# Expert stage: ScalarE's second-layer weight casts move from the up phase to the down phase, and GpSimd makes those low parts last

**Trace summary.** The page is one execution under the profiler, slowest core; times in us unless marked ns, Lnnn a source line. Parts: engine busy times, 40 slices in busy tenths (PEclk is TensorE's granted clock), DMA queues, the critical chain, the costliest instruction groups (busy, mean ns, idle before and its releaser), DMA issues.

```text
span 1285.7 us, 24228 instructions
## 1 busy us (share of the span) xinstructions
PE 1239.1 (96%) x8520; PEld 1085.9 (84%) x8520; DVE 851.0 (66%) x1952; ACT 525.3 (41%) x1144; POOL 524.0 (41%) x433
## 2 busy tenths in 40 slices
PE   6999999999999999999999999999999999999998
PEld 5778787887887899797898898898898898898997
DVE  5999999999999427874544544644644644644643
ACT  4876666666667343221322322322321421422410
POOL 2765434424435344624614515515515515515500
PEclk9999999999999997999999999999999999999999
DMA  4874655646536641201011011011011011011001
GB/s 131 275 252 154 253 213 170 235 128 236 204 103 244 229 165 56 76 2 66 1 67 66 0 65 65 0 65 65 0 65 65 0 65 65 0 65 65 0 0 73
DMA packets 72933, 130.18 MB, mean 101 GB/s; under 512 B 42016, under 2 KB 42016, under 8 KB 63648
## 3 DMA queue, kind: packets, MB, share of 16 engines
q1 hardware_dynamic: 72864, 129.27, 28.5%
HBM read 110.12 MB, written 19.14 MB: 101 GB/s over the span
## 4 chain that ended last, share of the span: by engine, by line
PE 72%; DVE 19%; ACT 4%; issue 2%; SPq 1%; POOL 1%; DMA 1%; ACTq 0%; DVEq 0%
PE banks L458 22%; PE banks L460 21%; PE banks L459 21%; DVE stats L957 7%; DVE rest L968 6%; DVE parts_f L1107 2%; PE banks L526 2%; ACT wd_hi L812 2%; PE banks L493 1%; PE banks L502 1%; PE banks L604 1%; DVE g_f L1013 1%; PE banks L519 1%; DMA q_nat<-in_q_dram 1%; POOL g_lo L1251 1%
## 5 line engine op out<-in xcount | busy, mean ns | idle before, releaser
L458 PE MATMUL banks<-xo_lo,w_hi 128*128 128x288 f32 x896 | 269.6, 301 | 9.9 <-DVE parts_f L1107 6.3
L1256 POOL TENSOR_TENSOR wd_lo<-wd_raw,wd_hi 128x512 fp32r<-128x512 f32 x80 | 101.2, 1296 | 423.1 <-ACT wd_hi L812 416.3
L459 PE MATMUL banks<-xo_hi,w_lo 128*128 128x288 f32 x896 | 264.9, 296 | 0.0
L460 PE MATMUL banks<-xo_hi,w_hi 128*128 128x288 f32 x896 | 264.1, 295 | 0.0
L1186 DVE SCALAR_TENSOR_TENSOR x<-banks,plan_e,x 128x512 f32<-128x512 f32 x126 | 94.4, 749 | 209.0 <-PE banks L460 209.0
L458 PE MATMUL banks<-wd_lo,h_hi 128*128 128x512 f32 x576 | 227.6, 395 | 0.0
L460 PE MATMUL banks<-wd_hi,h_hi 128*128 128x512 f32 x576 | 227.3, 395 | 0.0
L459 PE MATMUL banks<-wd_hi,h_lo 128*128 128x512 f32 x576 | 227.3, 395 | 0.0
L1107 DVE TENSOR_TENSOR parts_f<-banks,parts_f 128x288 f32<-128x288 f32 x320 | 143.7, 454 | 88.4 <-PE banks L460 56.8
L458 PEld LDWEIGHTS banks<-xo_lo,w_hi 128*128 128x128 f32 x896 | 168.6, 188 | 18.6 <-DVE parts_f L1107 9.2
L904 ACT ACTIVATE h_hi<-parts_f 128x288 fp32r<-128x288 f32 x192 | 83.8, 445 | 240.2 <-DVE parts_f L1107 240.1
(11 more groups left out here) (108 smaller groups left out, 2285.7 us busy)
## 6 DMA issues: line engine op xcount, KB each, us to landing
wu_raw<-in_moe_w_dram SPq DMA_DIRECT2D x32, 512.0 KB, 4.0
wd_raw<-in_moe_w_dram SPq DMA_DIRECT2D x32, 512.0 KB, 6.2
wu_hi<-kept_up_hi SPq DMA_DIRECT2D x14, 1024.0 KB, 5.6
wu_lo<-kept_up_lo SPq DMA_DIRECT2D x14, 1024.0 KB, 8.4
wd_hi<-kept_down_hi SPq DMA_DIRECT2D x14, 1024.0 KB, 6.1
wd_lo<-kept_down_lo SPq DMA_DIRECT2D x14, 1024.0 KB, 8.3
q_nat<-in_q_dram SPq DMA_DIRECT2D x64, 72.0 KB, 2.1
wu_raw<-in_moe_w_in_dram SPq DMA_DIRECT2D x8, 512.0 KB, 5.3
```

Source lines behind the costliest of these rows:

```text
L458: pe.matmul(to, a_hi, b_lo, start=first, stop=False, skip_group_check=added)
L459: pe.matmul(to, a_lo, b_hi, start=False, stop=False, skip_group_check=added)
L460: return pe.matmul(to, a_hi, b_hi, start=False, stop=last, skip_group_check=added)
L1256: pool.tensor_tensor(w_lo[stream][:, slot, piece, :], raw[stream][:, piece, :], w_hi[stream][:, slot, piece, :].bitcast(F32), ALU.subtract ...
```

**Timings so far.**

| what | value |
|---|---|
| three runs, us | 1284.62, 1289.42, 1289.69 |
| span of the profiled execution, us | 1285.7 |
| TensorE matmul busy, us | 1239.1 (96%) |
| VectorE busy, us | 851.0 (66%) |
| ScalarE busy, us | 525.3 (41%) |
| GpSimd busy, us | 524.0 (41%) |
| mean granted TensorE clock | 0.993 |

**Reference program.**

```python
N, D, E, F = (1152, 512, 8, 1024)
for e in range(E):
    h = np.maximum(x @ w1[e], 0.0)       # up
    ye = h @ w2[e]                       # down
    out += P[:, e:e + 1] * ye            # P: the normalised gate
```

**Patch.** ScalarE's four casts of the next half's second-layer weights stood after the third cell of the up phase; they now stand behind the seven first-layer casts, after the last product of the up phase. GpSimd's list is reordered in the same way: first-layer sums and low parts first, second-layer low parts after them. No instruction is added or removed.

```diff
@@ ScalarE, expert() @@
-                    if cell == 2 and not last:
-                        if first:
-                            act.wait_ge(down_done, KD * NU1)
-                        else:
-                            act.wait_ge(down2_done, TT * he)
-                        w2_high(he + 1, 1 - slot)
                 if not last:
                     act.wait_ge(up2_done, PRODUCTS * len(CELLS) * (he + 1))
                     for i in range(PRODUCTS):
                         w1_high(he + 1, i)
+                    if first:
+                        act.wait_ge(down_done, KD * NU1)
+                    else:
+                        act.wait_ge(down2_done, TT * he)
+                    w2_high(he + 1, 1 - slot)
@@ GpSimd @@
             w2_lows(0, 0)
-            w2_lows(1, 1)
             w1_sums(1)
             w1_lows(1)
+            w2_lows(1, 1)
             with pool.Fori(1, E) as e:
                 for half in range(HALVES):
-                    w2_lows(HALVES * e + half, half)
                     w1_sums(HALVES * e + half)
                     w1_lows(HALVES * e + half)
+                    w2_lows(HALVES * e + half, half)
```

**After the run.** New time over old: 0.9894, so faster.

The kernel after took 1276.40 us (median of four runs, 1273.88 to 1279.50), against 1289.56 us (median of four) for the kernel before. The ratio is 0.9894, with a 95% interval of 0.9877 to 0.9912, so 11 to 16 us came off. The span of the profiled execution went from 1285.7 to 1274.7 us, by 11.0 us. The instruction count is the same, 24228.

A forecast was written before the change was run, and what follows sets the result against it. The prediction took TensorE to bound the expert stage. Fifteen halves losing 0.82 us each gave 15 x 0.82 = 12.3 us off 1289.4 us, so 1277 us, with a range of 1270 to 1285 us.

The forecast's parts named there:

- a wait of TensorE: Expert stage, one place per half: a move on another engine counts only where it ends such a wait.
- 0.82 us of excess in one half: Fourth cell, TensorE's starts: three passes in 0.85 and 0.77 us, undisturbed 0.40; excess 0.45 + 0.37 us.
- no new wait in the down phase: Down phase: 2.17 us of ScalarE casts and 5.03 us of GpSimd low parts, wanted only in the next half's down phase.
- The way to the other side: Next up phase's first cells: GpSimd's 5.03 us delay first-layer sums, slowing VectorE; 12.3 us more, about 1302; slower 0.04.
- GpSimd's leaving the up phase: Up phase, where VectorE has little slack: GpSimd's subtractions leave it; nothing counted for that.

**Why the prediction was right.**

1276.4 us was measured, 1277 was forecast. The step that carried it was to look for a wait of TensorE, not for busy time. Before, ScalarE made four casts of 2.17 us together and only then copied product P1 of the fourth cell out of PSUM, the memory that TensorE's products are in; VectorE's sums start from that copy, and TensorE's later products wait for it and for the sums. The main cause of the gain is that this copy is no longer late. It is shown by a kernel that only exchanged the two, casts behind the copy in the same cell, with GpSimd's order untouched: 1276.4 us, ratio 0.9889 (0.9866 to 0.9912), the same as the full change, 0.9894. In the traces, from 600 us on, TensorE's waits fell from twenty, 6.2 us in all, to one of 2.0 us, in the third half, which the kernel before has too; the rest of what was lost shows not as a wait but as longer steps between TensorE's starts (three passes in 0.85 and 0.77 us in place of 0.40).

The size per half. The forecast read 0.82 us of excess in one half and took it 15 times, 12.3 us. The third to the fifteenth half, thirteen, gave 11.77 us between the traces, 0.905 each in the mean; the second half gave 0.65 us; the first gave nothing. In the first half 1.2 us were even lost in its first cell (6.28 us from copy to copy before, 7.48 us after), before the instructions that the change moves; there TensorE's granted clock was 0.77 before and 0.50 after from 500 to 504 us, so that loss goes with the clock in those executions and is not put down to the change. In the four other kernels traced, whatever their order, the clock there was 0.50 to 0.65 and the cell took 6.82 to 7.07 us. Without that loss the spans would differ by 12.2 us. The sum was right although one half's reading is a little low and the count of 15 a little high; that the two cancel so closely is luck.

That a cast ahead costs nothing until the copy's slack is used up was not in the forecast, and it explains why 2.17 us of casts cost only 0.82 to 0.97 us: with only two of the four casts ahead of the copy (1.03 us late) a half took 47.58 us, as with none, and with the four made twice, eight in all (4.28 us late), 50.62 us in every other half. The slack of about 1.2 us is an estimate from the kernel before: 2.08 us late less 0.82 to 0.97 us lost.

That the casts and the low parts would make no new wait in the down phase was right. GpSimd's list of a half, 5.04 us of second-layer low parts included, ended at 934.30 us, and the copy that follows the first product of the next up phase stood at 939.16 us. The way to the other side, GpSimd running into the next up phase and slowing VectorE, therefore did not come about.

That nothing was counted for GpSimd's leaving the up phase was right as well. With GpSimd's order alone changed, VectorE's low parts with both inputs in SBUF fell from 687 to 456 ns in the mean, and the kernel took 1290.1 us, ratio 0.9992 (0.9982 to 1.0002). The Trainium skill, SBUF — State Buffer, section "Who interferes with whom", says that a VectorE instruction with two SBUF inputs contends with a GpSimd instruction that reads SBUF, and one with at most one SBUF input, outside the modes that use two ports, does not. The traces agree: the low parts whose first input comes from PSUM took 449 ns before and 451 ns with GpSimd's order alone changed, while those with both inputs in SBUF took 687 and 456 ns. The lengthened ones were those of the fourth cell. The last two of them ended at 923.58 us in the kernel before; the first work of TensorE that waits for them, the fourth token tile of the down phase, started at 927.03 us.

**What to carry to other kernels.**

In an engine's list, put work that can be done at any time behind the short instruction on which another engine's chain starts, not ahead of it; an idle stretch on the lightly used engine is only of use if it lies where the work stands. Price such a place by its lateness less the slack, from the distance of the bound engine's starts, and not by the busy time of what is moved. A collision that lengthens instructions of an engine off the chain may be large in the busy time, here 39 us of VectorE, and worth nothing.

**What the runs showed of the hardware.**

With the four casts made twice, eight in all, ahead of the copy of P1, TensorE stood still for 2.40 us in the fourth cell of every half from the third to the fifteenth. After the breaks of the third and the fourth half its clock fell, and from there on after every other break. Windows of that run over two neighbouring halves (us, busy time and count of each engine, granted clock, DMA share, GB/s), with the break and what follows it:

```profile
938.00:940.20 2.20, 0.00 (x0) 0.00 (x0) 0.00 (x0) 2.20 (x5) 1.76 (x2) 1.00 0.00 0
940.20:944.00 3.80, 3.61 (x22) 3.25 (x23) 2.98 (x5) 0.76 (x3) 3.80 (x4) 1.00 0.00 0
...
988.60:990.80 2.20, 0.00 (x0) 0.00 (x0) 0.00 (x0) 2.20 (x5) 1.72 (x2) 1.00 0.00 0
990.80:993.00 2.20, 2.10 (x9) 2.10 (x10) 1.37 (x3) 0.39 (x2) 2.20 (x3) 0.52 0.00 0
993.00:995.00 2.00, 2.00 (x12) 2.00 (x12) 1.86 (x3) 0.40 (x2) 2.00 (x2) 0.68 0.00 0
995.00:997.00 2.00, 2.00 (x10) 1.60 (x9) 1.95 (x3) 1.48 (x4) 1.92 (x3) 1.00 0.00 0
```

After the first break the clock stays at 1.00 (2.4 GHz); after the second, equally long, it is at 0.52, nearly all of it at the lower level of 1.2 GHz, and TensorE's starts lie 0.24 us apart in place of 0.13 us. The first pass behind each break, and the two that follow the second:

```profile
940.27 0.40 PE L459 MATMUL banks<-xo_lo,w_hi 128*128 128x288 f32 x1 [2.40 <-ACT parts_f L912]
...
990.90 0.61 PE L459 MATMUL banks<-xo_lo,w_hi 128*128 128x288 f32 x1 [2.40 <-ACT parts_f L912]
991.31 0.44 PE L460 MATMUL banks<-xo_hi,w_lo 128*128 128x288 f32 x1
991.55 0.44 PE L461 MATMUL banks<-xo_hi,w_hi 128*128 128x288 f32 x1
```

That half lasted 1021.09 - 969.35 = 51.74 us, 1.12 us more than the 50.62 us of its neighbour. So it is in all twelve halves from the fourth to the fifteenth: in the 2 us behind the break the granted clock was 0.50 or 0.51 in the six that lasted 51.68 to 51.77 us, and 1.00 in the six that lasted 50.62 to 50.68 us. What decides which of two equal breaks costs the clock stays open here. The break of the kernel before, 915.75 - 915.27 = 0.48 us from start to start, left the clock at 1.00.
